# Attention: another order of the turns and scores, copies halved between ScalarE and VectorE, and two products moved to GpSimd

## The diff under test

The order on TensorE in a step becomes S0, S1, S2, mixed, PV, S3, T1, T3, last scores, turns of the next q and k, T2 (before: S0, S1, mixed, S2, PV, reciprocals, S3, T3, T1, last scores, T2, q and k). The reciprocals are turned with the mixed group, and the first tile's exponentials with T2. The copies of T2, T3 and of PV's result are cut in halves, one on ScalarE and one on VectorE; T1's copies go to ScalarE and the copy of k's high part to VectorE. The maximum of S3 is taken head by head. ScalarE takes the exponentials of S1 ahead of S0's. Of the four products of x with the reciprocals two are made by GpSimd in step 13 and two by VectorE inside step 15. The core of the diff, in the order VectorE, ScalarE, TensorE, GpSimd, then the changed helpers:

```diff
-            if now:
+            second = isinstance(kk, int) and now and not past
+            if second:
                 row_max(now[0], 0)
                 row_max(now[0], 1)
-            if older and not now:
-                final(*older)
             if past:
                 recips(past[0])
+            if after:
+                high_k(*after)
+            if older and not now:
+                final(*older, (0, 1))
+            if past and not now:
+                turned_half(*past, 3, 1, t3_done, t3_out)
+            if now:
+                if not second:
+                    row_max(now[0], 0)
+                    row_max(now[0], 1)
+                row_max(now[0], 2)
+            if past:
+                turned_last(*past)
...
             if after:
                 if isinstance(kk, int) and after[0] == 0:
                     dve.wait_ge(zeroed, 6)
                 tail_q(*after)
             if past:
-                turned_last(*past)
-            if now:
-                row_max(now[0], 2)
-            if past:
                 recip_rows(past[0])
+            at_end = isinstance(kk, int) and now and now[0] == PAIRS - 1
+            if at_end:
+                dve.wait_ge(x_norm, len(BY_POOL))
+                normalise(dve, x_raw, x_r[0][2], x_in, x_r_in, x_norm, 0, 2)
             if older and now:
                 final(*older)
             if now:
                 row_max(now[0], 3)
-                turned_halves(*now, 1, o_turns, t1_done, t1_out)
+                if past:
+                    turned_half(*past, 3, 1, t3_done, t3_out)
                 row_max(now[0], LAST)
-                turned_halves(*now, 2, t_ps, t2_done, t2_out)
+                if at_end:
+                    normalise(dve, x_raw, x_r[0][3], x_in, x_r_in, x_norm, 0, 3)
+                turned_half(*now, 2, 0, t2_done, t2_out)
 
...
+        def turned_half(n, i, u, s, src, turned, out):
+
+            wait(act, turned, n + 1)
+            c = u + 1
+            act.activation(pt[i][:, :, 0:c, u * P + s * D:u * P + (s + 1) * D],
+                           src[:, s, 0:2 * c * D].rearrange("p (h j w) -> p h j w", h=2, w=D), ACT.Copy)\
+               .then_inc(out, 1)
+
+        def final(n, i):
+
+            wait(act, pv_done, n + 1)
+            wait(act, stored[1 - i], 16 * ((n + i) // 2))
+            act.activation(attn_sb[:, O_HALVES[1]], o_ps[:, O0:O0 + S][:, O_HALVES[1]], ACT.Copy)\
+               .then_inc(out_done[1], 1)
...
         def step(kk, i):
             now, past, after = pair(kk, i), pair(kk, i, -1), pair(kk, i, 1)
+            older = pair(kk, i, -2)
             second = isinstance(kk, int) and now and not past
             if second:
+                exp(*now, 1)
                 exp(*now, 0)
-                exp(*now, 1)
+            if past:
+                guard(*past)
+                turned_half(*past, 2, 1, t_ps, t2_done, t2_out[1])
+                turned_first(*past)
             if after:
                 high_q(*after)
-                if not (isinstance(kk, int) and after[0] == 0):
-                    high_k(*after)
-            if past:
-                guard(*past)
-                turned_first(*past)
-            if after:
                 tail_k(*after)
             if now:
                 if not second:
+                    exp(*now, 1)
                     exp(*now, 0)
-                    exp(*now, 1)
                 exp(*now, 2)
+            if older:
+                final(*older)
+            if now:
+                for s in (1, 0):
+                    turned_half(*now, 1, s, o_turns, t1_done, t1_out)
             if past:
-                turned_third(*past)
+                turned_half(*past, 3, 0, t_ps, t3_done, t3_out[0])
             if now:
                 exp(*now, 3)
                 exp(*now, LAST)
...
             scores(*now, 0)
             scores(*now, 1)
             before_mixed()
-            turn_mixed(past, after)
-            scores(*now, 2)
+            if past:
+                scores(*now, 2)
+                turn_mixed(past, after)
+            else:
+                turn_mixed(past, after)
+                scores(*now, 2)
+            turned = [(out, now[0] + 2) for out in (q_out, k_out)]
             if older:
-                values(*older, (prep_out, 3 * now[0] + 5) if after else (t1_out, now[0]))
-            if past:
-                turn_recips(past[0])
+                values(*older, *(turned if after else [(t1_out, 2 * now[0])]))
             scores(*now, 3)
+            turn_tile(now[0], 1, o_turns, t1_done, (exp_done, exps(now[0], 1, 1)),
+                      *([(out, now[0] - 1) for out in out_done] if older else turned))
             if past:
                 turn_tile(past[0], 3, t_ps, t3_done, (r_row_done, past[0] + 1))
-            turn_tile(now[0], 1, o_turns, t1_done, (exp_done, exps(now[0], 1, 1)),
-                      (out_done, now[0] - 1) if older else (prep_out, 3 * now[0] + 5))
             scores(*now, LAST)
-            copied = [(t3_out, now[0])] if past else [(prep_out, 6), (tail_q_out, 2)]
-            turn_tile(now[0], 2, t_ps, t2_done, (exp_done, exps(now[0], 2, 1)), *copied)
             if ahead:
                 turn_qk(*ahead)
-
-
+            copied = [(out, now[0]) for out in t3_out] if past else [(out, 2) for out in (tail_k_out, tail_q_out)]
+            turn_tile(now[0], 2, t_ps, t2_done, (exp_done, exps(now[0], 2, 1)), *copied)
+
...
             if (after := pair(kk, i, 1)):
                 split(*after)
-            wi_halves(pair(kk, i)[0])
+            now = pair(kk, i)[0]
+            if isinstance(now, int) and now == PAIRS - 3:
+                for c in BY_POOL:
+                    normalise(pool, x_raw, x_r[0][c], x_in, x_r_in, x_norm, 0, c)
+            wi_halves(now)
 
...
             wait(dve, s_done, SCORES * n + max(u, 1))
-            if u < LAST:
+            if u < LAST - 1:
                 dve.tensor_reduce(heads_cols(negmax, u), s_pair(u), AX_X, ALU.max,
                                   negate=True).then_inc(max_done, 1)
+            elif u < LAST:
+                for h in range(2):
+                    dve.tensor_reduce(negmax[:, h * FULL + u:h * FULL + u + 1], s_pair(u)[:, h], AX_X, ALU.max,
+                                      negate=True).then_inc(max_done, 1)
...
             if past:
                 n, _ = past
-                ready((exp_done, exps(n, LAST, 0)), (t2_out, n + 1))
-                for h in range(2):
-                    last = turn_rows(t_ps, T0_AT + h * D, prob[0][h][:, :])
+                ready((exp_done, exps(n, LAST, 0)), (t2_out[0], n + 1), (t0_out, n + 1), (rec_done, n + 1), *waits)
                 for j in range(FULL):
                     last = turn_rows(t_ps, LAST_AT + j * D, prob4[:, j * P:(j + 1) * P])
                 last = turn_rows(t_ps, CORNER_AT, prob4[:, FULL * P:S])
+                last = turn_rows(t_ps, R_AT, recip[:, :])
...
+            if u == 2:
+                for h in range(2):
+                    last = turn_rows(dst, T0_AT + h * D, prob[0][h][:, :])
             last.then_inc(turned, 1)
```

More of the change, by code:

```diff
@@ L73, in load_recips, with normalise @@
                      r_rows[2 * k + h:2 * k + h + 1, cols].broadcast_to([P // 2, X_TILES * P]))          .then_inc(x_r_in[min(b, 2)][k], 16)
[L76 to L81, removed]
+def normalise(eng, x, r, x_in, x_r_in, x_norm, b, k):
+    eng.wait_ge(x_in[k], 16 * (b + 1))
+    eng.wait_ge(x_r_in[min(b, 2)][k], 32 * (max(b, 2) - 1))
+    eng.tensor_tensor(x[k][:, :], x[k][:, :], r, ALU.mult).then_inc(x_norm, 1)
 def attention_engines(nc, ctx, place, attn_t, wi, x_raw, x_in, xt0, x_hi_done, x_lo_done, r_all, x_r, x_r_in,
@@ L97, in attention_engines @@
     CAUSAL = 64
+    BY_POOL = (0, 1)
     SCALE = float(D) ** -0.5
@@ L111, in attention_engines @@
     SCORES = 4
+    MAXIMA = T + 1
+    O_HALVES = (slice(0, BANK - O0), slice(BANK - O0, S))
     WARM = 16
@@ L117, in attention_engines @@
     PIECES = [(j, max(j * P, a), b) for j in range(T) for a, b in ((0, O_SPLIT), (O_SPLIT, S)) if j * P < b]
-    T0_AT, TAIL_AT, LAST_AT, CORNER_AT = 0, P, P + D, P + D + FULL * D
-    assert CORNER_AT + D == BANK
+    R_AT, TAIL_AT, LAST_AT, CORNER_AT = 0, P, P + D, P + D + FULL * D
+    T0_AT = 2 * (FULL - 1) * D
+    assert CORNER_AT + D == BANK and T0_AT + P == BANK
     def sb(name, shape, dt):
@@ L184, in attention_engines @@
     t1_done, t2_done, t3_done = sem("t1_done"), sem("t2_done"), sem("t3_done")
-    t0_out, t1_out, t2_out, t3_out, corner_out = (sem(n) for n in ("t0_out", "t1_out", "t2_out", "t3_out",
-                                                                   "corner_out"))
+    t0_out, t1_out, corner_out = sem("t0_out"), sem("t1_out"), sem("corner_out")
+    t2_out, t3_out = [[sem(f"t{u}_out{s}") for s in range(2)] for u in (2, 3)]
     guard_done = sem("guard_done")
     rec_done = sem("rec_done")
-    r_turned = sem("r_turned")
     r_row_done = sem("r_row_done")
```

(106 more changed lines are left out.)

10 lines of the change are left out of this document (3 added, 7 removed).

## The program it belongs to

```python
scores = scale * np.matmul(q, k.transpose(0, 1, 3, 2))     # 4 batches, 8 heads, 576 rows, 64 wide
scores = np.where(mask, scores, -1000000000.0)             # causal in blocks of 64
attn = np.exp(scores - np.max(scores, axis=-1, keepdims=True))
attn = attn / (np.sum(attn, axis=-1, keepdims=True) + 1e-09)
x = np.matmul(attn, v)                                     # then heads side by side: 2304 x 512
h = x @ w_in                                               # 512 -> 2048
x = np.where(h > 0, h, np.exp(np.minimum(h, 0)) - 1) @ w_out
# then a layer of 8 experts on the rows whose skip score is positive, added to x
```

## Baseline

| | |
|---|---|
| time, median of three runs | 785.53 us |
| span of the profiled execution, first instruction to last (the page gives no other time for it) | 782.3 us |
| PE busy | 759.3 us, 97% |
| DVE busy | 522.8 us, 67% |
| ACT busy | 347.9 us, 44% |
| POOL busy | 244.7 us, 31% |
| chain that ended last | PE 87%, ACT 4%, DVE 3% |

### One profiled run, no edit

How to read it: one execution, slowest core, us unless ns; L and a number is a source line. 1 busy time by engine, 2 the same in 40 slices (tenths; PEclk the granted TensorE clock), 3 DMA queues, 4 the chain that set the end, 5 groups by cost and what they waited for, 6 DMA issues and landing times.

```text
span 782.3 us, 15660 instructions
## 1 busy us (share of the span) xinstructions
PE 759.3 (97%) x5214; PEld 641.8 (82%) x5215; DVE 522.8 (67%) x1328; ACT 347.9 (44%) x830; POOL 244.7 (31%) x238
## 2 busy tenths in 40 slices
PE   6999999999999999999999999999999999999995
PEld 5777777688899888888988988898877777878883
DVE  5888888854427974984797598436756997467342
ACT  5888888644322313223222222223443784446231
POOL 4988877845501201210121021000112132222211
PEclk9999999999999999999999999999999999999998
DMA  9666667561522112101210200501433997174000
GB/s 165 146 150 160 162 156 191 152 193 55 158 86 88 52 54 92 52 21 52 70 42 0 91 22 28 215 1 62 136 116 101 332 339 278 49 242 141 34 15 9
DMA packets 101062, 88.17 MB, mean 113 GB/s; under 512 B 63812, under 2 KB 78532, under 8 KB 100880
## 3 DMA queue, kind: packets, MB, share of 16 engines
q1 hardware_dynamic: 95584, 81.89, 35.2%
q0 software_dynamic: 3056, 5.00, 1.9%
q10 hardware_dynamic: 2368, 0.59, 0.4%
HBM read 72.26 MB, written 18.34 MB: 116 GB/s over the span
## 4 chain that ended last, share of the span: by engine, by line
PE 87%; ACT 4%; DVE 3%; issue 2%; POOL 2%; DMA 1%; DVEq 0%; SPq 0%; POOLq 0%; ACTq 0%
PE out_ps L1777 12%; PE h_ps L1777 12%; PE h_ps L1778 12%; PE h_ps L1779 12%; PE out_ps L1779 12%; PE out_ps L1778 12%; PE o_ps L695 5%; PE s_ps L679 3%; ACT prob L542 3%; PE t_ps L599 2%; PE out_ps L1913 1%; ACT pt L526 1%; PE s_ps L674 1%; POOL qk_lo L355 1%; PE lg_ps L1828 1%
## 5 line engine op out<-in xcount | busy, mean ns | idle before, releaser
L1602 ACT ACTIVATE ex<-h_ps 128x384 f32<-128x384 f32 x96 | 47.2, 491 | 272.5 <-PE h_ps L1779 272.5
L1777 PE MATMUL h_ps<-xt_hi,wi_hi 128*128 128x384 f32 x384 | 131.8, 343 | 0.0
L1778 PE MATMUL h_ps<-xt_lo,wi_hi 128*128 128x384 f32 x384 | 129.8, 338 | 0.0
L1779 PE MATMUL h_ps<-xt_hi,wi_lo 128*128 128x384 f32 x384 | 129.7, 338 | 0.0
L1425 DVE TENSOR_SCALAR ex<-ex 128x384 f32<-128x384 f32 x96 | 37.8, 394 | 130.9 <-ACT ex L1602 129.4
L1777 PE MATMUL out_ps<-wo_hi,gt 128*128 128x512 f32 x288 | 114.6, 398 | 0.0
L1779 PE MATMUL out_ps<-wo_hi,gt 128*128 128x512 f32 x288 | 113.9, 395 | 0.0
L1778 PE MATMUL out_ps<-wo_lo,gt 128*128 128x512 f32 x288 | 113.3, 393 | 0.0
L542 ACT ACTIVATE prob<-s_ps,negmax 128x128 f32<-128x128 f32 (+2 forms) x144 | 77.7, 553 | 13.6 <-DVE negmax L400 12.8
L1303 DVE CUSTOM_DVE_ANT_0 x2t<-x,w_raw 128x512 bf16<-128x512 f32 x108 | 82.8, 808 | 0.4
L1193 POOL TENSOR_TENSOR xt_lo<-x_raw,xt_hi 128x384 fp32r<-128x384 f32 x20 | 28.3, 1416 | 158.0 <-ACT xt_hi L1619 157.8
(11 more groups left out here) (187 smaller groups left out, 1622.8 us busy)
## 6 DMA issues: line engine op xcount, KB each, us to landing
w_raw<-in_moe_w_dram SPq DMA_DIRECT2D x56, 512.0 KB, 4.7
raw_qk<-in_q_dram SPq DMA_DIRECT2D x32, 144.0 KB, 3.4
attn_t<-attn_sb SPq DMA_DIRECT2D x16, 288.0 KB, 2.2
x_raw<-attn_t SPq DMA_DIRECT2D x24, 192.0 KB, 2.7
w_raw<-recip_rows SPq DMA_DIRECT2D x48, 96.0 KB, 2.9
out_dram<-x SPq DMA_DIRECT2D x18, 256.0 KB, 2.1
x_rows<-x SPq DMA_DIRECT2D x18, 256.0 KB, 2.6
v<-in_v_dram SPq DMA_DIRECT2D x32, 128.0 KB, 3.0
```

The costliest lines, as they stand in the source:

```text
L1602: act.activation(ex[:, f % 2], h_ps[:, f % 2, 0:NB], ACT.Exp).then_inc(ex_done, 1)
L1777: pe.matmul(dst, stat[0], mov[0], start=start, stop=False, skip_group_check=True)
L1778: pe.matmul(dst, stat[0], mov[1], start=False, stop=False, skip_group_check=True)
L1779: return pe.matmul(dst, stat[1], mov[0], start=False, stop=stop, skip_group_check=True)
```

## A guess before measuring

The prediction took TensorE to bound the attention step. It summed 785.5 + 1.2 (steady steps) - 1.0 (products at the end) to some 785.6 us, and predicted 785.5 us, range 782.5 to 788.5.

## On the chip

The kernel needs nearly the same time, 0.28% more.

The changed kernel takes 787.78 us (785.91 to 790.83, 22 runs), the kernel before 785.43 us (784.05 to 788.12, 22 runs beside it). The ratio is 1.0028, 95% interval 1.0018 to 1.0038: slower by 2.2 us, between 1.4 and 3.0. The time lies inside the range of the prediction (782.5 to 788.5), but the forecast was a time as good as unchanged, 785.5, and slower was the outcome that it gave the least chance. A change of 2.2 us clear of noise is not that.

A forecast was written before the change was run, and what follows sets the result against it.

The forecast's parts named there:

- TensorE bounds the step, and about 0.23 us of waits can be won: Attention pair of 9.10 us: TensorE busy 9.75 of 10 us, so some 0.23 us a pair is all to win.
- S0's wait: TensorE's idle time where S0 waits for S3's exponentials; with S3's maximum by heads the first could start 0.6 us earlier.
- T1 waits 0.2 to 0.4 us for ScalarE's half of PV's copy: T1, right behind S3, waits an estimated 0.2 to 0.4 us for that half, which stands behind S2's exponentials.
- The step comes to +0.1 us: Steady attention step: T1's wait against 0.23 us to save, about +0.1 us a step, 1.2 us in all.
- The products at the end give back 1.0 us: End of attention: products moved to GpSimd or VectorE's gaps no longer stand ahead of the maxima, about 1 us off.
- The sum: Whole kernel: 785.5 + 1.2 - 1.0, some 785.6 us, near nothing; likeliest time put at 785.5 us.
- T1's wait as the way to a slower end: T1 waits 0.5 us for ScalarE in every pair and the exponentials come late: about 789 us; chance of slower 0.29.

The follow-up runs named there:

- the run with the parts ahead of PV and behind S3 undone: Changed kernel with mixed group ahead of S2, T3 ahead of T1 and most copies on their old engines, q and k turns still ahead of T2: 791.53 us.

## Review

### Why the prediction was wrong

**The cause.** The change takes a step of the attention from 9.10 to 9.33 us, and 0.19 of the 0.23 us lie between the end of S3's exponentials and the start of PV (2.22 us before, 2.41 after). (S0 to S3 are the scores, T1 to T3 and the mixed group the turns of the exponentials, PV the product with v.) The new order puts T2 at the end of the step, behind the turns of the next q and k. T2's banks are those that the mixed group of the next step writes to, and the q and k turns share their banks with T1, so now copies that used to be covered stand on the path. In the kernel before, this order alone made the step 9.61 us and the time 791.20 us, 0.72% (0.50 to 0.94) more. The rest of the change wins back 0.28 of these 0.51 us. Copies in halves on two engines are shorter, and S2, now ahead of the mixed group, covers part of them; no run tells the two apart. What is left ahead of PV in the changed kernel is a row of copies: ScalarE comes to its half of T2's copy only behind the last exponentials, and works through exponentials, sums, that half, the first tile and q's copy without a break. PV comes 2.39 to 2.47 us behind S3's exponentials whether S0 starts 0.05 or 0.24 us behind them, so TensorE's own work does not set the stretch. With the order alone undone in the changed kernel the step stayed 9.33 us: T2 was turned earlier, but ScalarE came to its half of it about 1.0 us after it was there, behind the exponentials as before. With all undone but the small parts (PV's result copied in halves, S3's maximum by heads, S1's exponentials first, the products) it was 9.11 us, and from there the order of T2 and the turns of q and k alone makes 9.61. So the loss belongs to the rearrangement as a whole, and none of the parts that were undone singly is the one to undo.

**TensorE bounds the step, and about 0.23 us of waits can be won.** The forecast took this from TensorE's busy share of 97.5%. That share is 97% in the slower kernel too. It isn't a measure of slack: waits hide in matmul records that outlast the start of the next matmul. S0's wait, which was to be won, came out at 0.14 us before and 0.15 after, on average.

**T1 waits 0.2 to 0.4 us for ScalarE's half of PV's copy.** The wait is there, T1 starts 0.27 us on average behind S3's last matmuls. That it costs the step was wrong. With T3 turned first the wait was gone and the step was 9.31 us: ScalarE's own row of copies ahead of S3's exponentials takes as long, and the stretch from S3 to them, 1.74 us before and 1.80 after the change, was 1.79 us there.

**The step comes to +0.1 us.** This is the step of the forecast that failed: measured +0.23 us, because what the new order costs between S3's exponentials and PV was left out of the sum, put at nothing without a reason. Behind S3 the size came out close, +0.06 us, but by luck, since T1's wait wasn't what made it. Ahead of PV no account was drawn up: the forecast said of the copy of k's high part that it lies elsewhere in the step, and did not speak of ScalarE's half of T2, of the first tile's new place or of T2's. There 0.19 us were lost. A reader of the diff could have seen it: the mixed group's wait gained the first tile's copy, and T2's copy had lost the 0.5 us of q and k turns that covered it. The Trainium skill, "PSUM — Partial Sum Buffer", section "PSUM bank collisions raise a hardware error", says that accesses of two engines have to be ordered by semaphores for the whole bank in a quadrant of partitions, whichever bytes they touch. By that rule the mixed group may not start while any copy out of T2's banks is under way; the traces agree, it started 0.11 us after VectorE's copy ended in the kernel with the new order alone, and 0.21 us after ScalarE's in the changed one. No run here shows a collision.

**The products at the end give back 1.0 us.** On GpSimd two of them took 1.0 us each, with no wait for them in the trace, and S0 of pair 15 came 9.15 us after that of pair 14, for 9.59 before. But the last pair lost it again: from its S0 to the next layer's first matmul 12.48 us, 12.03 before. With everything undone but the small parts, the two stretches were 9.00 and 11.83 us, together 0.79 us less than before the change. So the estimate was nearly right for the products; in the changed kernel both stretches are longer than there, and that ate it.

**The sum.** +1.2 - 1.0 was forecast, +2.4 - 0.0 us came out at the end of the attention, 2.2 us in the measured ratio. (As written the forecast's sum gives 785.7 us, not 785.6; nothing hangs on it.) The forecast had named T1's wait as the way to a slower end; it came by another way, so that the time lies inside its range is luck.

**Open.** Which copy ends last ahead of PV in each step of the changed kernel isn't settled. With the first tile's copy taken out of ScalarE's row, the stretch to PV fell by 0.06 us only, and the turns of the reciprocals, put back behind PV, took that again. PV then stood at a steady 0.39 to 0.41 us behind VectorE's copy of k in every pair, which points to that copy, moved by the change from ScalarE to VectorE behind the reciprocals. Neither this move nor S2's place nor the halves of T2's copy was undone alone. And about 1 us of the median time of the kernel with all but small parts undone has no place in its trace, which shows the fastest of its ten executions.

### What to carry to other kernels

Where groups of matmuls share banks with each other, the order of the groups decides which copies are covered by other work. Before moving a group, list for each bank who must have read it before the next write, and what runs in between: two groups swapped cost 0.51 us in a step of 9.10 here. A single wait that is seen in the trace and taken away is worth nothing when another engine's row of work over the same stretch is as long; cut a step at its waits, compare the sums of the stretches, and undo parts together as well as singly.

### What the runs showed of the hardware

S0 waits for S3's exponentials. In the changed kernel it started 0.05 and 0.24 us after them in turn, from pair to pair, and steps of 9.47 and 9.19 us alternated, where they had been equal. The loop holds two pairs, and the 0.24 us stand where it starts anew; behind the loop the wait was 0.05 us. But the loop of the kernel before jumps back at the same place, and there S0 started 0.14 us after the exponentials in every pair of it. So what the jump back costs isn't shown.

The time from the end of a copy to the matmul that waits for it is not the copying engine's own: from VectorE's last copy of T2 to the mixed group it was 0.10 and 0.26 us in turn, from pair to pair, in the run with the parts ahead of PV and behind S3 undone, and 0.10 to 0.15 us in the kernel before with the new order alone; from ScalarE's copy of the first tile it was 0.21 us in the changed kernel, in the pairs in which the mixed group waits.
